# Attention output computed feature-major on TensorE, in a fused attention and two-MLP kernel

## The edit

The output product is turned round. Before, the queries (112x128) and the scores (128x128) are the weights, and the state (96 columns) and the values (48 columns) move through; the output is token-major. After, 32-column slices of the state and of the values are the weights, and queries and scores (128 columns) move; each product writes 32 partitions of the output bank, feature-major, so the three transposes are gone. A head has 48 features, so of each pair's three slices the middle one holds 16 features of either head; for it ScalarE puts two zero-padded copies of the values into `v_mid`, and it takes a product with the scores of each head. That makes 12 products with the state and 16 with the scores, where there were 4 and 8. The own term is written by GpSimd as the diagonal of the score tile (`affine_select`), and VectorE lays the masked scores over it with `copy_predicated`; `own_v`, the addition of `y` and its semaphores are gone. In the prologue, where the state is zero, the scaling of the state and its products are left out. The slots of the pieces are rearranged, and the prologue has 6 slots in place of 7.

```diff
+Q = 32
+REGIONS = DM // Q
...
-        own_v = tmp[:, PAIRS * SEG:PAIRS * SEG + DM]
-        y = tmp[:, PAIRS * SEG + DM:PAIRS * SEG + 2 * DM]
-        own = tmp[:, PAIRS * SEG + 2 * DM:PAIRS * SEG + 2 * DM + H]
+        own = tmp[:, PAIRS * SEG:PAIRS * SEG + H]
+        v_mid_words = PAIRS * 2 * Q
+        v_mid_all = tmp[:, PAIRS * SEG + H:PAIRS * SEG + H + 2 * v_mid_words]
+        v_mid = [v_mid_all[:, s * v_mid_words:(s + 1) * v_mid_words].rearrange("p (i q e) -> p i q e", i=PAIRS, q=2)
+                 for s in range(2)]
+        v_mid_put = [v_mid_all[:, s * v_mid_words:(s + 1) * v_mid_words]
+                     .rearrange("p (i z e) -> p i z e", i=PAIRS, e=Q // 2)[:, :, 0:4:3, :] for s in range(2)]
...
-        run_banks = [[att[0], att[1], att[2], att[2], att[1]]]
+        run_banks = [[att[0], att[1], att[2], att[2], att[0]]]
...
         def pro_pieces(slot):
-            order = [(0, 0), (1, 0)] if slot == 0 else [(slot - 1, 1), (slot - 3, 3), (slot - 2, 2), (slot - 1, 4), (slot + 1, 0)]
+            order = ([(0, 0), (0, 5), (1, 0), (1, 5)] if slot == 0 else
+                     [(slot - 1, 4), (slot - 1, 1), (slot - 2, 2), (slot - 2, 3), (slot + 1, 0), (slot + 1, 5)])
             return [(b, k) for b, k in order if 0 <= b < B]
 
 
-        PRO_SPLITS = {1: [0], 2: [1], 3: [2, 3], 4: [4], 6: [5]}
+        PRO_SPLITS = {1: [0], 2: [1], 3: [2, 3], 4: [4], 5: [5]}
 
 
         TILE_SPLITS = {0: [6], 1: [7]}
 
 
+        RUN_SLOTS = {0: 2, 4: 2, 5: 3, 1: 4, 2: 5, 3: 5}
+
         def run_pieces(slot):
-            where = [(b, k, 3 * b + k + 2) for b in range(B) for k in (1, 2, 3)]
-            where += [(b, 0, max(2, 3 * b + 1)) for b in range(B)] + [(b, 4, 3 * b + 3) for b in range(B)]
-            return sorted([(b, k) for b, k, at in where if at == slot], key=lambda p: p[1])
+            return [(b, k) for k, first in RUN_SLOTS.items() for b in range(B) if slot == 3 * b + first]
 
         PRO, RUN = (pro_pieces, pro_banks), (run_pieces, run_banks)
-        PRO_SLOTS = B + 3
+        PRO_SLOTS = B + 2
...
-            def decayed(b, a, c):
+            def decayed_keys(b, a, c):
                 m = place_of(b, c)
                 rk, w, tm = units[m]
                 pool.wait_ge(rk_loaded[m], 16 * taken(b, c))
                 pool.wait_ge(back_done, a + 1)
                 nc.gpsimd.tensor_tensor(rk[:, 1], rk[:, 1], segs(back)[:, :, 1:SEG], ALU.mult).then_inc(kt_done, 1)
-                pool.wait_ge(fwd_done, a + 1)
-                nc.gpsimd.tensor_tensor(rk[:, 0], rk[:, 0], segs(fwd[:, :])[:, :, 0:C], ALU.mult).then_inc(rt_done, 1)
 
             def own_products(b, a, c):
                 m = place_of(b, c)
@@ -313,29 +316,45 @@
                 pool.wait_ge(stored, 16)
                 nc.gpsimd.tensor_tensor(tm[:, 0, :], tm[:, 0, :], u_bc, ALU.mult).then_inc(rku_done, 1)
 
-            def own_values(b, a, c):
-                rk, w, tm = units[place_of(b, c)]
+            def own_diagonal(b, a, c):
+                nc.gpsimd.affine_select(out=a_sets[0 if c is not None else b % 2], in_=own.unsqueeze(2).to_broadcast([P, H, C]),
+                                        compare_op=ALU.is_equal, fill=0.0, base=0, pattern=[[0, H], [1, C]],
+                                        channel_multiplier=-1).then_inc(diag_done, 1)
+
+            def decayed_queries(b, a, c):
+                m = place_of(b, c)
+                rk, w, tm = units[m]
+                pool.wait_ge(fwd_done, a + 1)
+                nc.gpsimd.tensor_tensor(rk[:, 0], rk[:, 0], segs(fwd[:, :])[:, :, 0:C], ALU.mult).then_inc(rt_done, 1)
+
+            def queries_and_diagonal(b, a, c):
                 pool.wait_ge(own_done, a + 1)
-                if some(a):
-                    pool.wait_ge(y_done, a)
-                nc.gpsimd.tensor_tensor(own_v.rearrange("p (h d) -> p h d", h=H), tm[:, 2, :].rearrange("p (h d) -> p h d", h=H),
-                                        own.unsqueeze(2).to_broadcast([P, H, D]), ALU.mult).then_inc(own_v_done, 1)
-
-            decayed(0, 0, None)
+                pool.wait_ge(y_full, a)
+                decayed_queries(b, a, c)
+                own_diagonal(b, a, c)
+
+            decayed_keys(0, 0, None)
+            decayed_queries(0, 0, None)
+            own_products(0, 0, None)
             for b in range(1, B):
-                decayed(b, b, None)
-                own_products(b - 1, b - 1, None)
-                own_values(b - 1, b - 1, None)
-            own_products(B - 1, B - 1, None)
-            own_values(B - 1, B - 1, None)
+                decayed_keys(b, b, None)
+                pool.wait_ge(own_done, b)
+                if b - 1 >= 2:
+                    pool.wait_ge(y_full, b - 2)
+                own_diagonal(b - 1, b - 1, None)
+                decayed_queries(b, b, None)
+                own_products(b, b, None)
+            pool.wait_ge(own_done, B)
+            pool.wait_ge(y_full, B - 2)
+            own_diagonal(B - 1, B - 1, None)
...
             with pool.Fori(0, STEPS - 1) as c:
                 for b in range(B):
-                    decayed(b, B * (c + 1) + b, c)
                     own_products(b, B * (c + 1) + b, c)
-                    own_values(b, B * (c + 1) + b, c)
+                    decayed_keys(b, B * (c + 1) + b, c)
+                    queries_and_diagonal(b, B * (c + 1) + b, c)
...
                     if k == 1:
                         act.wait_ge(kt_turned, a + 1)
                         if some(a):
                             act.wait_ge(outer_full, a)
                         nc.scalar.copy(kt_tok[:, :], banks[3][:, 0:PAIRS * KROWS]).then_inc(kt_kept, 1)
+                        act.wait_ge(tm_loaded[m], 16 * taken(b, c))
+                        act.wait_ge(v_mid_zeroed, 1)
+                        if some(a - 1):
+                            act.wait_ge(y_full, a - 1)
+                        middle = tm[:, 2, :].rearrange("p (i x) -> p i x", i=PAIRS)[:, :, Q:2 * Q]
+                        nc.scalar.copy(v_mid_put[b % 2], middle.rearrange("p i (q e) -> p i q e", q=2)).then_inc(v_mid_done, 1)
                     if k == 3:
-                        act.wait_ge(y_turned, a + 1)
+                        act.wait_ge(y_full, a + 1)
                         nc.scalar.copy(x_view(x_hi, step, b), banks[4][:, 0:DM].rearrange("p (k t) -> p k t", k=KT)).then_inc(xhi_done, 1)
 
...
+                    p_last = segs(back)[:, :, 0:1]
                     if k == 0:
                         dve.wait_ge(w_loaded[m], 16 * taken(b, c))
                         if some(a):
                             dve.wait_ge(kt_done, a)
-                            dve.wait_ge(scaled, 2 * a)
+                        if c is not None:
+                            dve.wait_ge(scaled, 2 * (a - B))
                         nc.vector.tensor_tensor_scan(back[:, ::-1], w[:, 1:WSEG][:, ::-1], back_add[:, ::-1], 0.0,
                                                      ALU.mult, ALU.add).then_inc(back_done, 1)
                         dve.wait_ge(back_done, a + 1)
                         if some(a):
                             dve.wait_ge(rt_done, a)
-                        p_last = segs(back)[:, :, 0:1]
                         nc.vector.reciprocal(segs(fwd_add[:, :])[:, :, 0:1], p_last).then_inc(start_done, 1)
-                        if some(2 * a - 2 * B + 2):
-                            dve.wait_ge(added, 2 * a - 2 * B + 2)
+                    if k == 5:
+                        dve.wait_ge(start_done, a + 1)
+                        nc.vector.tensor_tensor_scan(fwd[:, :], w[:, 0:PAIRS * SEG], fwd_add[:, :], 0.0, ALU.mult, ALU.add).then_inc(fwd_done, 1)
+                    if k == 1:
+                        dve.wait_ge(diag_done, a + 1)
+                        for q in range(2):
+                            if c is not None:
+                                dve.wait_ge(added, 2 * (a - B) + q + 1)
+                            dve.wait_ge(scores_full, 2 * a + q + 1)
+                            if c is not None:
+                                st = state[b][ODD * q:ODD * q + D, :, D * q:D * q + D]
+                                nc.vector.tensor_tensor(st, st, p_last[ODD * q:ODD * q + D].to_broadcast([D, PAIRS, D]), ALU.mult).then_inc(scaled, 1)
+                            nc.vector.copy_predicated(scores[:, 4 * q:4 * q + 4, :], later[:, :].bitcast(i32).unsqueeze(1).to_broadcast([P, 4, C]),
+                                                      banks[q][:, :].rearrange("p (h t) -> p h t", h=4)).then_inc(masked, 1)
+                    if k == 4:
+                        dve.wait_ge(rku_done, a + 1)
+                        if some(a):
+                            dve.wait_ge(diag_done, a)
+                        nc.vector.reduce_sum(own.rearrange("p (q i) -> p i q", q=2),
+                                             tm[:, 0, :].rearrange("p (i q d) -> p i q d", i=PAIRS, q=2), AX.X).then_inc(own_done, 1)
+                    if k == 2:
```

(96 more changed lines are left out.)

## The computation

```python
for t in range(S):
    cur = np.einsum('bhd,bhe->bhde', u[None] * kt, vt)
    y[:, :, t] = np.einsum('bhd,bhde->bhe', rt, state + cur)
    state = wt[:, :, :, None] * state + np.einsum('bhd,bhe->bhde', kt, vt)
x = y.transpose(0, 2, 1, 3).reshape(B * S, H * D)
h = x @ w_in;  g = h * np.clip(h + 3.0, 0.0, 6.0) / 6.0;  x = g @ w_out
h = x @ w_in2; g = h * (1.0 / (1.0 + np.exp(-h)));        out = g @ w_out2
```

## The kernel as it stood

| | |
|---|---|
| median time | 977.9 us |
| span of the profiled execution | 976.2 us |
| TensorE (PE) busy | 949.0 us, 97% |
| VectorE (DVE) busy | 489.5 us, 50% |
| ScalarE (ACT) busy | 306.9 us, 31% |
| GpSimd (POOL) busy | 142.8 us, 15% |
| PE busy from 200 to 300 us (first MLP with attention) | 98.94 of 100 us |
| DVE, ACT, POOL busy there | 62.10, 27.15, 25.61 us |
| granted clock from 10 to 30 us, of full speed | 0.52, then 0.50 |

### Profiler output for the unedited kernel

How to read it: one execution, slowest core, us unless ns; L and a number is a source line. 1 busy time by engine, 2 the same in 40 slices (tenths; PEclk the granted TensorE clock), 3 DMA queues, 4 the chain that set the end, 5 groups by cost and what they waited for, 6 DMA issues and landing times.

```text
span 976.2 us, 13697 instructions
## 1 busy us (share of the span) xinstructions
PE 949.0 (97%) x5084; PEld 827.5 (85%) x5084; DVE 489.5 (50%) x723; ACT 306.9 (31%) x493; POOL 142.8 (15%) x134
## 2 busy tenths in 40 slices
PE   6779999999999999999999999999999999999998
PEld 6768887888888788888888889999999999999997
DVE  7866746663765566376634553333233332333332
ACT  2232223223222322222234453233233332332322
POOL 5733302320422133023200000000000000000000
PEclk7779999999999999999999999999999999999999
DMA  8551130303110211303020200000000000000000
GB/s 230 187 166 54 53 105 1 105 0 105 52 52 25 80 52 52 104 1 105 0 97 33 98 33 1 1 32 0 0 32 0 32 0 0 32 0 0 33 1 33
DMA packets 13366, 48.52 MB, mean 50 GB/s; under 512 B 1568, under 2 KB 2208, under 8 KB 13344
## 3 DMA queue, kind: packets, MB, share of 16 engines
q1 hardware_dynamic: 13344, 48.23, 15.8%
HBM read 43.50 MB, written 4.72 MB: 49 GB/s over the span
## 4 chain that ended last, share of the span: by engine, by line
PE 89%; DVE 3%; issue 2%; POOL 2%; DMA 2%; ACT 1%; SPq 0%; DVEq 0%; ACTq 0%; POOLq 0%
PE bank L621 14%; PE bank L623 13%; PE bank L622 13%; PE bank L645 7%; PE bank L647 7%; PE bank L646 7%; PE bank L633 6%; PE bank L635 6%; PE bank L634 6%; PE bank L696 4%; PE bank L677 2%; PE bank L693 2%; PE bank L687 2%; DMA x<-w_fm 1%; DVE tmp L492 1%
## 5 line engine op out<-in xcount | busy, mean ns | idle before, releaser
L621 PE MATMUL bank<-x_hi,w_hi 128*128 (+1 forms) x576 | 231.9, 403 | 1.2 <-DVE x_lo L533 1.2
L623 PE MATMUL bank<-x_hi,w_lo 128*128 (+1 forms) x576 | 227.8, 395 | 0.0
L622 PE MATMUL bank<-x_lo,w_hi 128*128 (+1 forms) x576 | 227.2, 394 | 0.0
L356 ACT CAST g_hi<-g 128x512 fp32r<-128x512 f32 x192 | 119.1, 620 | 289.0 <-PE bank L647 144.3
L464 DVE TENSOR_TENSOR g<-g,bank 128x512 f32<-128x512 f32 x96 | 65.9, 687 | 244.4 <-ACT g L350 244.4
L471 DVE TENSOR_TENSOR g_lo<-g,g_hi 128x512 fp32r<-128x512 f32 x192 | 145.0, 755 | 0.9 <-ACT g_hi L356 0.9
L348 ACT ACTIVATE g<-bank,half 128x512 f32<-128x512 f32 x96 | 66.2, 689 | 215.8 <-PE bank L623 215.0
L466 DVE SCALAR_TENSOR_TENSOR g<-g,bank 128x512 f32<-128x512 f32 x96 | 65.9, 687 | 132.6 <-ACT g L348 132.6
L647 PE MATMUL bank<-w_hi,g_lo 128*128 128x384 f32 x384 | 129.5, 337 | 0.0
L645 PE MATMUL bank<-w_hi,g_hi 128*128 128x384 f32 x384 | 129.5, 337 | 0.0
L623 PEld LDWEIGHTS bank<-x_hi,w_lo 128*128 128x128 f32 x576 | 108.8, 189 | 24.1
(11 more groups left out here) (82 smaller groups left out, 873.5 us busy)
## 6 DMA issues: line engine op xcount, KB each, us to landing
unit_in<-rkv_tm SPq DMA_DIRECT2D x23, 576.0 KB, 6.4
unit_in<-rk_fm SPq DMA_DIRECT2D x23, 448.0 KB, 4.2
x<-w SPq DMA_DIRECT2D x8, 768.0 KB, 4.8
unit_in<-w SPq DMA_DIRECT2D x8, 768.0 KB, 4.3
unit_in<-w_fm SPq DMA_DIRECT2D x23, 226.2 KB, 2.9
out<-tmp SPq DMA_DIRECT2D x5, 768.0 KB, 3.3
out<-tmp SPq DMA_DIRECT2D x4, 192.0 KB, 1.9
x<-rkv_tm SPq DMA_DIRECT2D x1, 576.0 KB, 14.8
```

What stands on the lines that cost most here:

```text
L356: nc.scalar.copy(g_hi[:, p, :], g[:, p, :]).then_inc(ghi_done, 1)
L621: nc.tensor.matmul(h_ps[j % 2][:, :], wh, xh, start=k == 0, stop=False)
L622: nc.tensor.matmul(h_ps[j % 2][:, :], wh, xl, start=False, stop=False)
L623: last = nc.tensor.matmul(h_ps[j % 2][:, :], wl, xh, start=False, stop=k == KT - 1)
```

## Expected

The prediction took TensorE to bound the kernel behind the start. From 977.9 us it took 6 us for the loop's products, 4 us of waits and 5 us in the prologue, giving 963 us, range 937 to 987.

## Measured

Change in run time: -3.3%.

The kernel after takes 945.91 us in the median (944.04 to 946.84, 4 runs), where the kernel before takes 977.93 (974.6 to 979.27). The ratio is 0.9674, with a 95% interval of 0.9644 to 0.9704: 32.0 us less. I forecast 963 us, in a range of 937 to 987, so the way was right and the gain less than half of what came. In two profiles of the same kernel after, the first MLP began at 48.68 and at 50.68 us; parts of the time smaller than that are not split here.

The account below looks back on a forecast made before the run.

Parts of the forecast that it names:

- That TensorE bounds this stretch: Behind the start, TensorE is busy 98.94 of 100 us between 200 and 300 us; a unit costs what its matmuls take.
- What was removed per unit: Per attention unit: state products 0.90 us, score products 1.73 us, three transposes counted as 0.3 us; 2.93 us in all.
- What was added: Per unit, 28 products in 56 passes of 128 moving columns at 0.047 us: 2.63 us, 0.3 us less than removed.
- a case in which half of each pass is hidden: New block's 32-column weights load into four column groups in turn; with half a pass hidden, about 1.9 us against 3.8.
- the sum of 963 us: 977.9 less 6 us for the loop's 20 units, 4 us of waits and 5 us in the prologue.
- The strongest way to the other side: Loop: column groups don't overlap, weight loads lie open; 4.5 us a unit, 1.6 more than before; 1001 us; slower: chance 0.23.
- TensorE's waits of 5.2 us for GpSimd: At the score line; scores one slot later behind GpSimd's products should free most of the 5.2 us, counted as 4.
- The start, forecast 5 us shorter: Prologue, ending at 52.39 us: zero state's scaling and products, final transposes and a slot drop out; 5 us gained.
- The own term as a diagonal: Prologue: GpSimd gets a diagonal over 1024 columns in place of the own values, counted within the 5 us gained.

## Looking back

### Why the forecast had the right way and less than half of the gain

**The main cause.** Most of the 32.0 us that the kernel after is faster come of this: the turned products write 32 partitions each, four such column groups of TensorE work at the same time, and TensorE sets the pace of the first MLP's stretch. Per unit, the 2.96 us of output products and transposes became one block of 1.67 us, with 0.12 us given back at its borders: 1.17 us, or 23.4 us over the 20 units that run beside the first MLP. The other parts are 5.2 us of waits that the new slots took away and a start that is 2 to 4 us shorter. With the turned products undone, their pieces back in the old slots, and the diagonal, the mask and the prologue's left-out zero state kept as in the kernel after, the kernel took 979.6 us, and its stretch with the first MLP, without the waits for GpSimd, was 24.6 us longer.

**That TensorE bounds this stretch, and that its time per unit is the price.** Right. PE was busy 98.94 us of 100 and is now busy 100.00, and the sum by parts nearly closes: 23.4 us of products and 5.2 us of waits, less 0.7 us by which a wait at the entry grew, make 27.9, where the stretch is 29.0 us shorter in one profile and 30.0 in the other.

**What was removed per unit, forecast as 2.93 us.** Right; 2.96 by the trace.

**What was added: 28 turned products, which are 56 passes, forecast at 0.047 us each, 2.63 us.** This is the step that failed. I took 0.068 us a pass from the scores' line of the kernel before, whose products use two halves of the array in turn, worked out 1.9 us for a case in which half of each pass is hidden, and then took about the middle between 3.8 and 1.9 without a reason for it. The block measured 1.67 us, 0.030 us a pass, below even the 1.9. The saving per unit was 1.2 us in place of 0.3, and over the loop 23 us in place of 6; these 17 us are about as much as the sum of 963 us was too high; the waits and the start missed by 1 to 3 us each, one to either side. With the same products issued so that one, two or four groups were in turn, the block took 5.01, 2.79 and 1.67 us and the kernel 1011.7, 967.8 and 945.9. A pass takes 0.11 us in its own group, whichever the case, and 56 / 4 x 0.11 = 1.54 us is near what was measured. The kernel before had no row of this shape. Its passes of 128 weight columns and 48 moving ones took 0.108 us, and those of 128 and 96 0.11 us; that 32 and 128 would take the same could be guessed from them, not known.

**The strongest way to the other side: groups that don't overlap and weight loads that lie open, 0.08 us a pass, 1001 us.** Its price was near: without overlap, by order alone, the kernel took 1011.7 us. The 0.08 us were in truth 0.11, and the trace shows no open loads: with one group in turn, too, it has each load beside the matmul before its own (loads at 214.33 and 214.55, two each, matmuls at 214.44 and 214.66). And its condition doesn't hold for the order of the kernel after. The group, `n % 4`, changes with every product, and that was in the diff.

**TensorE's waits of 5.2 us for GpSimd, of which I counted 4 as freed by scores one slot later.** Right, and for the most part by the reason given. All five went; with the first unit's scores and their scan put back by one slot they came back as 3.6 us in five waits, and the stretch with the first MLP took 3.4 to 4.4 us more.

**The start, forecast 5 us shorter.** It was too high: 3.7 and 1.7 us in the two profiles. The reasons given hold in part. With the zero state's scaling and products put back, the kernel took 946.46 us, 0.5 us more, which is no difference that these runs can tell. What belongs to the turned products is larger: with them undone, which brings back the copy to `y`, its transposes and a slot, the start was 3 to 6 us longer in the profiles. How that divides among transposes, slot and narrower products wasn't tried.

**The own term as a diagonal.** It gives nothing by itself: with the products turned back and the diagonal kept, the kernel took 979.6 us, 1.0027 (1.0009 to 1.0045) of the kernel before. Its worth, by argument, is that no token-major sum is left for which the output would have to be turned.

### What to carry to other kernels

Where TensorE is the bound and a float32 product has an output of 48 or 96 columns a piece, it is worth trying to make the small side the weights and to let products that follow each other write different groups of 32 (or 64) partitions; here more products then cost less time. The order of issue decides: the same 28 products took three times as long when those of one group followed each other, 5.01 us, and that is more than the 2.96 us of the products and transposes that they replaced. When pricing such a block, count the passes of the fullest group, at the price of a pass alone in its group (0.11 us here), and don't take a point between two guesses. Count the borders too: matmuls beside a change of shape lasted up to 0.11 us longer.

### What the runs showed of the hardware

**Weight loads overlap matmuls in flight though they share their rows.** All these products have 112 or 128 rows of weights. From the timeline of the weight loads in the kernel after:

```profile
212.64 0.60 PEld L732 LDWEIGHTS bank<-unit_in,x 112*32 112x32 f32 x24
213.22 0.11 PEld L736 LDWEIGHTS bank<-x,unit_in 128*32 128x32 f32 x1
213.22 0.11 PEld L736 LDWEIGHTS bank<-x,tmp 128*32 128x32 f32 x1
213.23 0.21 PEld L736 LDWEIGHTS bank<-x,unit_in 128*32 128x32 f32 x3
```

The loads of line 736 start at 213.22, while the state's last matmuls are still going (line 732's end at 213.51 by the trace, which models the ends of matmuls) and 0.10 us ahead of the matmuls that use them (213.32). The Trainium skill, TensorE: Matmul & The Clock Gate, Part 3, says that a weight load overlaps matmuls in flight only when the row group differs. This trace doesn't agree: the loads share the rows of the matmuls beside them, and are hidden. (The same part also speaks of a background weight buffer, for which a load is pulled ahead. That would fit; no run here tests it.) With one group in turn even the columns are the same, and each load of 0.11 us still lies beside the matmul before, ahead of its own matmuls, which start at 214.44 and 214.66:

```profile
214.33 0.22 PEld L744 LDWEIGHTS bank<-x,unit_in 128*32 128x32 f32 x2
214.55 0.22 PEld L744 LDWEIGHTS bank<-x,tmp 128*32 128x32 f32 x2
```

**A wait of 1.9 us can cost twice.** Of the two kernels with the turned products undone, the one with its transposes in the slot just ahead of the matmuls that need them (991.35 us) has five waits of PE of up to 1.9 us. From its stretches (columns: stretch; its length and busy us and instructions of PE, PEld, DVE, ACT, POOL; granted clock; DMA share and GB/s):

```profile
140.00:160.00 20.00, 18.14 (x84) 14.71 (x83) 8.68 (x14) 6.14 (x11) 2.02 (x2) 1.00 0.51 129
180.00:200.00 20.00, 20.00 (x121) 17.04 (x120) 13.36 (x21) 5.50 (x10) 5.71 (x5) 1.00 0.31 99
220.00:240.00 20.00, 18.14 (x106) 15.24 (x105) 7.68 (x14) 4.18 (x8) 0.82 (x2) 0.94 0.40 110
240.00:260.00 20.00, 20.00 (x90) 16.15 (x90) 10.14 (x15) 7.34 (x12) 6.14 (x6) 0.97 0.07 18
320.00:340.00 20.00, 18.14 (x85) 14.97 (x84) 6.29 (x11) 4.92 (x9) 2.01 (x2) 0.91 0.44 128
500.00:520.00 20.00, 18.09 (x91) 15.15 (x90) 5.70 (x11) 4.30 (x7) 0.00 (x0) 0.91 0.32 118
```

The granted clock of a stretch is a mean over it; it has two levels, 1.2 GHz (0.50) and 2.4 GHz (1.00). Each of these stretches but those from 180 and 240 us has a wait. In the one from 220 us PE is idle for 1.86 us and the granted clock is 0.94, and in the next it is 0.97, though PE is busy there all the time. The stretches from 320 and 500 us, with a wait each, have 0.91. The wait of 1.86 us at 147 us left the clock at 1.00, and so did the one between 400 and 440 us. The stretch with the first MLP was 12.3 us longer than that of the same products in earlier slots (535.0 and 522.7), and the waits make only 9.4 - 2.4 = 7.0 us of it. An estimate of the rest from these rows: a stretch of 20 us at 0.94 of the clock loses 0.06 x 20 us, and the four stretches under 1.00 lose (0.06 + 0.03 + 0.09 + 0.09) x 20 = 5.4 us, where 5.3 are missing. Behind 80 us the kernel with the earlier slots has no stretch of the first MLP under 1.00. So by these figures the clock accounts for the rest, though nothing was changed to test it; why two of the five waits cost nothing isn't shown.

**A masked copy costs hardly more than a multiplication.** `copy_predicated` over 128x512 elements took 728 ns on VectorE, the multiplication with the mask that it replaces 686 ns, and the diagonal of 128x1024 elements on GpSimd 1092 ns; PE waited for none of them in the loop of the kernel after.
